# Attention and two feed-forward layers on one core: one block of products placed earlier, one sum placed earlier, one store split over two queues

## What was changed

- TensorE's order in the last attention step: one turned half, the values products, then the other five halves. Before it was three halves, the values products, three halves.
- VectorE's order there: in the last step the copy of tile 95's second half stands ahead of the low part of head 14's output, in place of behind it.
- In block 2 of the last layer (the third) VectorE's sum 6 stands ahead of the low part 1 and gate 2, in place of behind both.
- The first half of the last tile is stored by ScalarE's queue, the second by SyncE's as before.

```diff
@@ block.sync
             store_results(B - 1)
-            for h in range(2):
-                which, done = result_done(B - 1, LAST)
-                sync.wait_ge(which, done + h)
-                sync.dma_start(out_r[B - 1, :, LAST, ts(h, LAST_COLS)], result[LAST][:, ts(h, LAST_COLS)]).then_inc(stored, 16)
+            which, done = result_done(B - 1, LAST)
+            sync.wait_ge(which, done + 1)
+            sync.dma_start(out_r[B - 1, :, LAST, ts(1, LAST_COLS)], result[LAST][:, ts(1, LAST_COLS)]).then_inc(stored, 16)
             sync.wait_ge(stored, 16 * (NT * B + 1))
@@ block.scalar
             for tile_ in COPIES[0]:
                 copy_result(B - 1, tile_)
 
+            which, done = result_done(B - 1, LAST)
+            act.wait_ge(which, done)
+            act.dma_start(out_r[B - 1, :, LAST, ts(0, LAST_COLS)], result[LAST][:, ts(0, LAST_COLS)]).then_inc(stored, 16)
@@ block.vector
                 copy_turned(3 * n - 3, 0)
                 invert_sums(3 * n - 1, 1)
+                if n == GROUPS:
+                    copy_turned(3 * n - 1, 1)
                 if n < GROUPS:
...
                 if n < GROUPS:
                     row_max(3 * n + 2)
-                copy_turned(3 * n - 1, 1)
+                    copy_turned(3 * n - 1, 1)
@@ block.vector
                 mix(n, 5)
+                if n == 2:
+                    mix(n, 6)
                 g_lo(n, 1)
                 gate(n, 2)
-                mix(n, 6)
+                if n != 2:
+                    mix(n, 6)
                 g_lo(n, 2)
@@ block.tensor
                 if n < GROUPS:
                     scores(3 * n)
-                for i, j in halves[:3]:
-                    turn_probs(i, j)
-                if n < GROUPS:
+                    for i, j in halves[:3]:
+                        turn_probs(i, j)
                     scores(3 * n + 1)
+                else:
+                    turn_probs(*halves[0])
                 u, part = (n - 3) // 2, (n - 3) % 2
                 for c in range(TH * part, TH * part + TH):
                     times_values(u, c)
+                if n == GROUPS:
+
+                    for i, j in halves[1:3]:
+                        turn_probs(i, j)
```

## What the kernel has to compute

```python
def _attn_ref(q, k, v, proj):                  # q, k, v: (2, 8, 768, 64); proj: (64, 6)
    B, H, S, D = q.shape
    scale = 1.0 / np.sqrt(D)
    q_bits = (np.einsum('bhsd,dk->bhsk', q, proj) > 0).astype(np.int64)
    k_bits = (np.einsum('bhsd,dk->bhsk', k, proj) > 0).astype(np.int64)
    powers = 2 ** np.arange(n_bits)
    mask = np.sum(q_bits * powers, -1)[:, :, :, None] == np.sum(k_bits * powers, -1)[:, :, None, :]
    scores = scale * np.matmul(q, k.transpose(0, 1, 3, 2))
    scores = np.where(mask, scores, -1000000000.0)
    scores = scores - np.max(scores, axis=-1, keepdims=True)
    attn = np.exp(scores)
    attn = attn / (np.sum(attn, axis=-1, keepdims=True) + 1e-09)
    return np.matmul(attn, v)

x = attn_out.transpose(0, 2, 1, 3).reshape(1536, 512)
h = np.maximum(np.maximum(x @ w1, x @ w2), x @ w3)      # 512 -> 768
x = h @ w_out                                           # 768 -> 512
h = x @ w_in                                            # 512 -> 2048
g = h * (1.0 / (1.0 + np.exp(-1.702 * h)))
return g @ w_out2                                       # 2048 -> 512
```

## Baseline

| what | before |
|---|---|
| time, median of 3 runs (lowest to highest) | 672.28 us (672.04 to 672.43) |
| profiled execution: its time, its span | 672.6 us, 670.8 us |
| TensorE matmuls busy | 663.7 us (99% of the span) |
| VectorE, ScalarE, GpSimd busy | 495.9, 346.6, 474.2 us |
| chain that ended last | 88% TensorE, 6% GpSimd, 2% issue |
| granted TensorE clock | 1.0 of full speed |

### Profiler output for the unedited kernel

The page is one execution under the profiler, slowest core; times in us unless marked ns, Lnnn a source line. Parts: engine busy times, 40 slices in busy tenths (PEclk is TensorE's granted clock), DMA queues, the critical chain, the costliest instruction groups (busy, mean ns, idle before and its releaser), DMA issues.

```text
span 670.8 us, 11966 instructions
## 1 busy us (share of the span) xinstructions
PE 663.7 (99%) x3892; PEld 576.8 (86%) x3892; DVE 495.9 (74%) x976; ACT 346.6 (52%) x761; POOL 474.2 (71%) x538
## 2 busy tenths in 40 slices
PE   8999999999999999999999999999999999999998
PEld 6776777777777699999999999988898988989896
DVE  6878878788788799869778963678877666555554
ACT  6887777877777630011103453555545554454433
POOL 6774756788876899968870528799987776777710
PEclk9999999999999999999999999999999999999999
DMA  6673836638352111111110201212232124212102
GB/s 159 152 161 102 192 88 155 151 88 187 91 132 75 34 32 32 32 32 33 32 40 25 95 1 33 79 48 80 79 93 64 64 78 143 64 64 65 45 18 94
DMA packets 58492, 54.17 MB, mean 81 GB/s; under 512 B 28640, under 2 KB 47488, under 8 KB 58432
## 3 DMA queue, kind: packets, MB, share of 16 engines
q1 hardware_dynamic: 56784, 53.02, 29.2%
q10 hardware_dynamic: 1648, 0.39, 0.3%
HBM read 32.51 MB, written 3.15 MB: 53 GB/s over the span
## 4 chain that ended last, share of the span: by engine, by line
PE 88%; POOL 6%; issue 2%; ACT 1%; DVE 1%; DMA 1%; DVEq 0%; ACTq 0%; POOLq 0%
PE psO L1544 10%; PE psS L1522 10%; PE psR L1530 9%; PE psR L1628 7%; PE psR L1627 7%; PE psR L1629 7%; PE psS L1627 6%; PE psS L1628 6%; PE psS L1629 6%; PE psS L1730 4%; PE psS L1729 4%; PE psS L1728 4%; POOL w_lo L736 3%; PE psR L1470 1%; POOL w_raw L727 1%
## 5 line engine op out<-in xcount | busy, mean ns | idle before, releaser
L577 POOL TENSOR_SCALAR probs<-probs,lone,inv 128x768 f32<-128x768 f32 x96 | 93.9, 985 | 58.6 <-DVE inv L1145 58.5
L736 POOL TENSOR_TENSOR w_lo<-w_raw,w_hi 128x256 fp32r<-128x256 f32 x96 | 79.2, 838 | 44.6 <-ACT w_hi L982 43.9
L1128 DVE TENSOR_REDUCE neg_max<-psS 128x1 f32<-128x768 f32 x96 | 91.2, 950 | 12.9 <-PE psS L1522 8.7
L803 ACT ACTIVATE probs<-psS,neg_max 128x768 f32<-128x768 f32 x96 | 86.5, 901 | 15.7 <-DVE neg_max L1128 15.6
L560 POOL TENSOR_SCALAR w_hi<-w_raw 128x256 fp32r<-128x256 f32 (+1 forms) x79 | 49.0, 624 | 50.2 <-PE psS L1629 28.9
L812 ACT ACTIVATE probs_t<-psR 128x384 f32<-128x384 f32 x131 | 60.7, 491 | 31.2 <-PE psR L1530 30.7
L1530 PE MATMUL psR<-ident,probs 128*128 128x128 f32 x576 | 74.6, 273 | 0.4 <-POOL probs L577 0.2
L1530 PEld LDWEIGHTS psR<-ident,probs 128*128 128x128 f32 x576 | 66.5, 140 | 5.5 <-POOL probs L577 2.1
L1544 PE MATMUL psO<-probs_t,v_raw 128*64 128x384 f32 x384 | 68.8, 494 | 0.0
L1379 DVE TENSOR_TENSOR v_raw<-psR,early 128x384 f32<-128x384 f32 x64 | 35.3, 552 | 32.4 <-PE psR L1629 32.2
L1384 DVE TENSOR_TENSOR v_raw<-v_raw,bits 128x384 f32<-128x384 f32 x64 | 53.7, 841 | 6.7 <-ACT bits L1005 4.3
(11 more groups left out here) (275 smaller groups left out, 1881.5 us busy)
## 6 DMA issues: line engine op xcount, KB each, us to landing
w_raw<-in_moe_w_in SPq DMA_DIRECT2D x16, 512.0 KB, 3.4
w_raw<-in_moe_w_out SPq DMA_DIRECT2D x32, 256.0 KB, 2.7
w_raw<-in_moe_w SPq DMA_DIRECT2D x9, 512.0 KB, 3.8
h_lo<-w_hi SPq DMA_DIRECT2D x22, 192.0 KB, 3.3
h_hi<-w_hi SPq DMA_DIRECT2D x18, 192.0 KB, 3.4
w_raw<-in_q SPq DMA_DIRECT2D x16, 192.0 KB, 3.6
v_raw<-in_v SPq DMA_DIRECT2D x16, 192.0 KB, 2.5
stacks<-w_hi SPq DMA_DIRECT2D x16, 192.0 KB, 3.3
```

The lines of the kernel that those rows point to most:

```text
L577: pool.tensor_scalar(probs[i % PROBS][:, :], probs[i % PROBS][:, :], lone[:, i % 6:i % 6 + 1], inv[:, i % 6:i % 6 + 1], ALU.add, ALU.mult) ...
L736: pool.tensor_tensor(in2_slot(w_lo, n, which), in2_raw(n, PARTS2[which]), f32(in2_slot(w_hi, n, which)), ALU.subtract).then_inc(in2_split, 1)
L803: act.activation(probs[i % PROBS][:, :].rearrange("p (a b) -> p a b", a=2), psS[i % 2][:, :, 0:HALF], ACT.Exp, bias=neg_max[:, i % 6:i % 6 ...
L1128: dve.tensor_reduce(neg_max[:, i % 6:i % 6 + 1], psS[i % 2][:, :, 0:HALF], AX.XY, ALU.min).then_inc(max_ready, 1)
```

## On the chip

The edit hardly moved the run time (+0.13%).

| | before | after |
|---|---|---|
| time, median of 22 runs each (lowest to highest) | 672.12 us (671.74 to 672.81) | 673.22 us (672.57 to 673.61) |
| ratio of after to before | | 1.0013, 95% interval 1.0007 to 1.0019 |
| profiled execution: its time, its span | 672.6 us, 670.8 us | 672.77 us, 671.0 us |
| TensorE matmuls, VectorE busy | 663.7 us, 495.9 us | 663.4 us, 498.1 us |

The kernel is 1.1 us slower. That is within the bound of 0.2%, but it lies clear of noise and outside the range of the prediction, whose sum went the other way.

What follows compares the result with a forecast made beforehand. The prediction took TensorE to bound the kernel in all three places. Gains of 0.3 (last attention step), 0.2 (moved sum) and 0.1 us (split store) made 0.6 us off 672.28, or 671.7 us, range 671.1 to 672.6 us.

Steps and rivals of the forecast that it cites:

- TensorE bounds the kernel: Whole kernel: TensorE busy 99% of the span, 88% of the chain of waits; removing no TensorE work returns only idle time.
- The sum: Forecast total over three places: 0.3 + 0.2 + 0.1 = 0.6 us off 672.28 us, giving 671.7 us.
- Last attention step, 0.3 us expected: Attention's last step: values products behind the first turned half let tile 94 be normed early, removing about 0.3 us of waiting.
- The ring of three PSUM banks: Last attention step: ScalarE's two 0.49 us copies free banks just in time for back-to-back halves, 0.1 us to spare.
- Moved sum in block 2 of the last layer: Third block's sums: the next product's operand is ready two VectorE operations earlier, so a TensorE wait of 0.2 us goes.
- Split store: Kernel end: a free queue starts the second half's store at about 668.18 instead of 668.30 us, gaining 0.1 us.
- The way to a loss that the prediction named: Kernel end: ScalarE's idle queue lands its store after 4.2 us, at about 672.0 instead of 670.4, making 673.4 us.
- the chance of 0.86: Whole kernel: chance given to no change within the 0.2% bound (1.34 us); faster had 0.08, slower 0.06.

## Review

### Why the prediction was wrong

**The main cause.** In the last attention step the change puts one VectorE copy, that of the very last turned half, ahead of a subtraction (the low part of head 14's output) that could have run before it. VectorE then starts its next chain of additions 0.46 us later against TensorE (1.22 us in place of 0.76 us behind the first feed-forward product). That is just enough for a GpSimd copy of weights to start first, 0.14 us ahead where it was 0.26 us behind. The two engines hold each other up there for 25 us, and the order of the start decided how that was shared out: VectorE's chain became 0.98 us longer and GpSimd's stretch 1.45 us shorter. GpSimd was not what TensorE waited for; VectorE was, twice: TensorE fell back by 0.52 us and 0.49 us, at 241 and 260 us. With that VectorE order put back alone, the kernel took 671.99 us in place of 673.22 us; with that order alone put into the kernel before, it took 673.09 us. With everything changed but GpSimd's copy held back for 0.3 us, the kernel took 672.14 us although VectorE started as late as in the changed kernel. So it is the order at the meeting that turns the late start into a loss. The late start is the other half of it: an estimate from the traces puts TensorE's slack against this chain at about 0.4 us (VectorE reached its first feed-forward sum 1.44 us later, and TensorE lost 1.0 us of it), and 0.46 us of lateness uses that up.

The Trainium skill, page "SBUF — State Buffer", section "SBUF: two separate sides", says that VectorE and GpSimd share one pair of SBUF ports as an exclusive lock, held for the whole instruction by whichever starts first, when the VectorE instruction has two SBUF inputs and the GpSimd instruction reads SBUF. The traces agree: the same GpSimd copy took 0.40 us when it started first and 1.11 us when VectorE's addition of two SBUF operands had started 0.26 us earlier. Over the long stretch the traces show in what coin the lost lead was paid: against before, single VectorE additions became about a third of a microsecond longer (1.38 us in place of 1.04 us), others as much shorter, and at the end of the 25 us three such steps had stayed. They leave open why it is three and no more.

**What failed in the prediction, point by point.**

- The prediction said that TensorE bounds the kernel, since it was busy 99% of the span, and that a change which removes no TensorE work can only return idle time. This is the step that failed. The sum priced TensorE's order and the ring of banks and had no term for VectorE's new order in the last attention step, and a new order off TensorE can make new idle time. The diff moved an in-order engine's ready work behind work that waits; in the trace before that engine had been idle for 2.38 us ahead of the subtraction at 227.81 us, and behind it stood a chain busy for 24.79 us of the 25.1 us from 228.9 to 254 us. So a wait for VectorE was possible, and +1.0 us was missing from the sum, which made the sign wrong.
- Last attention step, 0.3 us expected: the 0.33 us wait for tile 94's norm went, as said, but TensorE gained only 0.05 us. The ring of three PSUM banks, said to be free "just in time, with 0.1 us to spare", was not: among the five halves in a row the weight loads stood still for 0.22 us, up to 227.24 us. The half that follows the gap goes into the bank of the first of the five, whose copy by ScalarE ran from 226.63 to 227.12 us.
- Moved sum in block 2 of the last layer, 0.2 us expected: right in mechanism and size. The 0.44 us gap of the weight loads is gone, and TensorE gains 0.24 to 0.27 us there against the kernel before, in all four traces with the moved sum.
- Split store, 0.1 us expected from an earlier issue: the issue did come 0.29 us earlier against the last sums (before, it began at 668.34 us, not at 668.30 us as the prediction had it), but the second half landed 2.34 us after it in place of 2.05 us, and the end of the span kept its distance of 3.53 us. The prediction took the time to landing as fixed. The DMA engines were 98% and 102% busy from 668 to 670 us, before and after, so the transfers themselves are the likely limit; no run tests that alone.
- The way to a loss that the prediction named, a landing after 4.2 us from ScalarE's idle queue, did not come: it was 2.3 us. Its time for that case, 673.4 us, is near the measured 673.22 us by luck.
- The range, 671.1 to 672.6 us, was too narrow on the side of loss. For the sum moved in block 2 the prediction asked when the instructions pushed back are needed; for VectorE's order in the attention step it did not ask. The outcome was still within 0.2% of before, which had the chance of 0.86.

The terms as measured in the traces, +0.52 and +0.49 us for the two waits, -0.05 for the last attention step, -0.24 for the moved sum, 0 for the store, and a drift of +0.07 between 260 and 455 us that no single wait explains, make about +0.8 us. The medians say +1.1 us, and the interval of the ratio, 1.0007 to 1.0019, reaches from 0.5 to 1.3 us.

### What to carry to other kernels

When a diff reorders an in-order engine that is off the critical path, look at what stands behind the moved instruction: an instruction that waits for the last result holds back ready work, and a chain without gaps hands the delay on until another engine waits. When VectorE and GpSimd both run without a pause on SBUF operands, read their instruction durations beside their start order: a busy row holds waiting too. Here a start 0.46 us later let the other engine in first and cost 1.0 us. Holding the engine that had slack, for 0.3 us, won it back.

### What the runs showed of the hardware

- A GpSimd copy of 128x256 elements took 0.40 or 0.41 us in the three traces where it started ahead of VectorE's addition and 1.04 to 1.11 us in the four where it started 0.12 to 0.26 us behind it.
- One execution of the kernel before had a VectorE multiplication of 128x384 elements that took 2.92 us where the six other traces have 0.63 to 1.22 us for it. It began while a GpSimd instruction ran, three more followed on GpSimd without a gap, each 0.76 or 0.77 us long, and it ended 0.41 us after the last of them. In the six other traces two or more of these four took 1.05 to 1.11 us. That looks like VectorE shut out for several turns in a row. It cost TensorE 0.47 us in that execution, so a profiled pair can hide half of a 1 us difference.
- Executions differ without any change: at 222 us, ahead of everything that the change touches, the seven traces lie up to 0.84 us apart, and nearly all of that arose in the first 6 us.
- The last store on a queue that had been idle since its first loads landed in 2.3 us, no slower than the store beside it on the busy queue (2.3 us), though those loads of 192 KB had taken 4.2 us.
- With the DMA engines 98% and 102% busy (before, after), the last two stores of 128 KB landed 0.37 to 0.38 us apart, by one queue (before) and by one queue each (after); in the five other traces it was 0.36 to 0.37 us. Issuing the last one 0.29 us earlier did not bring its landing forward.
